# Reordered GpSimd and SP lists in an attention and two-layer MLP kernel

### What does this kernel compute?

```python
# q, k, v: 2 x 8 heads x 768 x 64; proj: 64 x 6; two layers with w_in 512 x 2048, w_out 2048 x 512
q_bucket = np.sum(((q @ proj) > 0) * 2 ** np.arange(6), axis=-1)      # k_bucket alike
scores = np.where(q_bucket[..., :, None] == k_bucket[..., None, :], scale * q @ k.T, -1e9)
attn = softmax(scores) @ v
x = attn.transpose(0, 2, 1, 3).reshape(1536, 512)
h = x @ w_in;  x = np.where(h > 0, h, np.exp(np.minimum(h, 0)) - 1) @ w_out
h = x @ w2_in; out = (s * np.maximum(h, 0) ** 2 + b) @ w2_out
```

### What does the change do?

Four lists are reordered; the work itself is the same. SP: the copies for k, x and q, the loads of qk and w, and the writing (put_inv) and fetching (get_inv) of the reciprocals change places; the w slot of pair i+1 is loaded in pair i, slot 0 before the first pair. GpSimd: the w split goes from behind v to the place of the first x split, the first x split behind the second third, the second x split behind the v split. TensorE: `counts` stands behind both transposes of its unit. ScalarE and VectorE: `onehot` and `penalty` stand behind both splits of the transposed halves.

```diff
--- before.py
+++ after.py
@@ -307,33 +307,32 @@
                 sp.dma_start(x_main[n][low, :], x_second[low, :]).then_inc(second_moved[n], 16)
 
             def pair(i, prev=True, nxt=True, after=True):
-                if prev:
-                    get_inv(i, -1)
                 copy_k(2 * i + 1, 1)
                 if prev:
                     move_second(i - 1, 0)
+                    get_inv(i, -1)
+                put_inv(i, 0)
                 load_v(2 * i + 1)
-                load_w(0, i, 0, i)
-                put_inv(i, 0)
-                get_inv(i, 0)
                 if nxt:
                     copy_q(2 * i + 2, 0)
                 if prev:
                     move_second(i - 1, 1)
+                get_inv(i, 0)
                 if after:
                     load_qk(2 * i + 4, 0)
+                if nxt:
+                    load_w(0, i + 1, 0, i + 1)
                 put_inv(i, 1)
-                get_inv(i, 1)
                 if nxt:
                     copy_k(2 * i + 2, 0)
                 move_first(i, 0)
+                get_inv(i, 1)
                 put_inv(i, 2)
                 if nxt:
                     load_v(2 * i + 2)
-                get_inv(i, 2)
-                if nxt:
                     copy_q(2 * i + 3, 1)
                 move_first(i, 1)
+                get_inv(i, 2)
                 if after:
                     load_qk(2 * i + 5, 1)
                 put_inv(i, 3)
@@ -347,6 +346,7 @@
             load_qk(2, 0)
             copy_q(1, 1)
             load_qk(3, 1)
+            load_w(0, 0, 0, 0)
             pair(0, prev=False)
             with sp.Fori(1, PAIRS - 2) as i:
                 pair(i)
@@ -435,16 +435,16 @@
 
             def pair(i, prev=True, nxt=True):
                 split_third(i, 0)
-                if prev:
-                    split_x(i - 1, 0)
+                split_w(at(wa_hi, i), at(wa_lo, i), i, 0, i + 1)
                 if nxt:
                     split_qk(2 * i + 2, 0)
                 split_third(i, 1)
                 if prev:
-                    split_x(i - 1, 1)
+                    split_x(i - 1, 0)
                 split_third(i, 2)
                 split_v(2 * i + 1, 1)
-                split_w(at(wa_hi, i), at(wa_lo, i), i, 0, i + 1)
+                if prev:
+                    split_x(i - 1, 1)
                 if nxt:
                     split_qk(2 * i + 3, 1)
                 split_third(i, 3)
@@ -610,12 +610,12 @@
                         pe.wait_ge(k_copied, 16 * head)
                     scores(u + AHEAD, (k + AHEAD) % UNITS)
                 transpose_probs(i, u, k, 0)
+                transpose_probs(i, u, k, 1)
                 if follows and t == CODE_A:
                     counts(head, 0)
                 if follows and t == CODE_B:
                     buckets_out(2 * head + 1)
                     counts(head, 1)
-                transpose_probs(i, u, k, 1)
                 if third == 0 and not (first and k < 2 * HT):
                     times_v(i, k // HT - 2, range(4, TILES))
                 if third != 0 and not (first and k < HT):
@@ -723,9 +723,9 @@
                 if k < UNITS - 1 or more:
                     exp(u + 1, (k + 1) % UNITS)
                 split_hi(i, u, k, 0)
+                split_hi(i, u, k, 1)
                 if (k < TILES or more) and t in (CODE_A, CODE_B):
                     onehot(head, par, t - CODE_A)
-                split_hi(i, u, k, 1)
                 if more and t == SCALE_UNIT:
                     scale_q(head + 1, 1 - par, i + 1 + k // TILES)
                 if more and t == ROUND_UNIT:
@@ -850,10 +850,9 @@
                     row_minimum(u + AHEAD, (k + AHEAD) % UNITS)
                 if third != 0:
                     split_lo(i, u, k, 0)
+                    split_lo(i, u, k, 1)
                 if follows and t in (CODE_A, CODE_B):
                     penalty(head, par, t - CODE_A)
-                if third != 0:
-                    split_lo(i, u, k, 1)
                 if follows and t == SIGN_B:
                     write_bits(head)
 
```

### What did one profiled run look like?

How to read it: one execution, slowest core, us unless ns; L and a number is a source line. 1 busy time by engine, 2 the same in 40 slices (tenths; PEclk the granted TensorE clock), 3 DMA queues, 4 the chain that set the end, 5 groups by cost and what they waited for, 6 DMA issues and landing times.

```text
span 809.0 us, 12158 instructions
## 1 busy us (share of the span) xinstructions
PE 769.8 (95%) x3800; PEld 643.8 (80%) x3800; DVE 406.1 (50%) x688; ACT 344.8 (43%) x657; POOL 287.7 (36%) x230
## 2 busy tenths in 40 slices
PE   8897988888898999999999999999999999999998
PEld 6786877777777888888888888888888888888886
DVE  4886777777787756424333442334233433333323
ACT  6986877876787622223222322123212222221221
POOL 3567686777857858200000056672000000000000
PEclk9999999999999999999999999999999999999999
DMA  5565746656555334200000022330000100010001
GB/s 145 122 142 128 161 101 153 138 120 143 133 121 125 61 89 135 66 1 1 0 1 1 0 62 93 104 103 2 1 0 1 52 0 0 0 52 0 0 0 52
DMA packets 46312, 52.77 MB, mean 65 GB/s; under 512 B 8912, under 2 KB 34768, under 8 KB 46288
## 3 DMA queue, kind: packets, MB, share of 16 engines
q1 hardware_dynamic: 46064, 52.13, 25.9%
q10 hardware_dynamic: 224, 0.33, 0.2%
HBM read 32.73 MB, written 3.19 MB: 44 GB/s over the span
## 4 chain that ended last, share of the span: by engine, by line
PE 67%; DMA 11%; POOL 8%; issue 7%; SPq 4%; DVE 1%; POOLq 1%; ACT 0%; ACTq 0%; DVEq 0%
PE h_ps L576 32%; PE acc L594 32%; DMA w_raw<-x_second 6%; DMA inv_dram<-row_inv 4%; POOL kt L385 3%; POOL x_other L405 2%; SPq L306 1%; POOL wa_hi L429 1%; POOL pt_hi L395 1%; SPq L259 1%; POOL xt_hi L408 1%; POOL pt_lo L397 1%; DMA planes_raw<-planes_dram 0%; SPq L299 0%; PE pt_ps L542 0%
## 5 line engine op out<-in xcount | busy, mean ns | idle before, releaser
L770 ACT ACTIVATE r_sb<-h_ps 128x512 f32<-128x512 f32 x96 | 57.4, 598 | 367.3 <-PE h_ps L576 367.3
L910 DVE TENSOR_SCALAR g_sb<-e_sb,sb_scale 128x512 f32<-128x512 f32 x48 | 27.8, 580 | 158.3 <-ACT e_sb L773 158.3
L804 DVE TENSOR_REDUCE row_min<-s_ps 128x1 f32<-128x768 f32 x96 | 91.4, 953 | 30.9 <-PE s_ps L529 30.8
L542 PE MATMUL pt_ps<-cst,probs 128*128 128x128 f32 x576 | 89.7, 278 | 13.2 <-DVE pt_lo L811 12.0
L908 DVE SCALAR_TENSOR_TENSOR g_sb<-e_sb,h_ps 128x512 f32<-128x512 f32 x48 | 33.0, 687 | 137.1 <-ACT e_sb L773 136.6
L542 PEld LDWEIGHTS pt_ps<-cst,probs 128*128 128x128 f32 x576 | 66.7, 140 | 29.7 <-DVE pt_lo L811 19.8
L693 ACT ACTIVATE probs<-s_ps,row_min 128x768 f32<-128x768 f32 x96 | 86.8, 904 | 2.8 <-DVE row_min L804 0.9
L576 PE MATMUL h_ps<-xt_hi,wa_lo 128*128 (+1 forms) x192 | 74.7, 389 | 0.0
L576 PE MATMUL h_ps<-xt_lo,wa_hi 128*128 (+1 forms) x192 | 74.7, 389 | 0.0
L576 PE MATMUL h_ps<-xt_hi,wa_hi 128*128 (+1 forms) x192 | 74.7, 389 | 0.0
L576 PE MATMUL h_ps<-xt_hi,wb_hi 128*128 (+1 forms) x192 | 74.7, 389 | 0.0
(11 more groups left out here) (93 smaller groups left out, 1603.2 us busy)
## 6 DMA issues: line engine op xcount, KB each, us to landing
qt<-kt SPq DMA_DIRECT2D x45, 192.0 KB, 4.3
w_raw<-w_in_dram SPq DMA_DIRECT2D x32, 256.0 KB, 2.8
w_raw<-w_out_dram SPq DMA_DIRECT2D x32, 256.0 KB, 2.9
all_inv<-inv_dram SPq DMA_DIRECT2D x32, 192.0 KB, 4.1
raw<-qk_dram SPq DMA_DIRECT2D x15, 384.0 KB, 3.9
raw_v<-v_dram SPq DMA_DIRECT2D x16, 192.0 KB, 3.7
out_dram<-o_sb SPq DMA_DIRECT2D x12, 256.0 KB, 2.1
kt<-kt SPq DMA_DIRECT2D x15, 192.0 KB, 4.6
```

The source lines that it names most:

```text
L542: last = nc.tensor.transpose(pt_ps[n][:, r * P:(r + 1) * P], probs[k % 2][:, (n * HT + r) * P:(n * HT + r + 1) * P], ident)
L804: nc.vector.tensor_reduce(row_min[:, k:k + 1], s_ps[k % 2][:, :, 0:HALF], AX.XY, ALU.min).then_inc(min_done, 1)
```

### What were the times without the change?

| | before |
|---|---|
| median of 3 runs | 808.53 us (808.24 to 809.97) |
| profiled execution | 810.82 us, span 809.0 us |
| PE busy over the span | 769.8 us (95%) |
| DVE, ACT, POOL busy | 406.1, 344.8, 287.7 us |
| granted TensorE clock | 1.0 of full speed |
| one pair, 182.95 to 217.65 us: busy PE, ACT, DVE, POOL | 29.91, 26.96, 26.00, 25.29 us of 34.70 |
| POOL wa_hi L429, wa_lo L431 (a w split), in that pair | 1.03, 2.40 us |
| POOL x_other L405, xt_hi L408, xt_lo L410 (an x split), in that pair | 1.01, 0.51, 1.00 us |
| POOL x_other L405 waiting for DMA x_second, 80 to 305 us | 48.4 us, 14 times |
| ACT pt_raw L681 waiting for POOL pt_lo L397, 80 to 305 us | 38.6 us, 18 times |
| PE prep_ps L498 waiting for POOL kt L385, 80 to 305 us | 11.9 us, 10 times |
| PE pt_ps L542 waiting for DVE pt_lo L811, 80 to 305 us | 8.8 us, 22 times |

### What happened to the run time?

The kernel now needs 3.0% less time.

The changed kernel takes 784.87 us (782.37 to 785.48, 4 runs); the kernel before took 808.91 us (808.24 to 809.97, 4 runs). The ratio is 0.970, with a 95% interval of 0.967 to 0.972: 24 us less. The profiled execution took 782.37 us, its span is 780.6 us, 28.4 us under the span before; it was the fastest of the four, and the profiled one before (810.82 us) was above its median, so the traces differ by more than the 24 us.

The account below looks back on a forecast made before the run. The prediction took a ring of waits through GpSimd and SP, not TensorE, to set the attention part's pace. 2.2 + 0.8 = 3.0 us a pair, about 18 us off in all, gave 791 us, range 782 to 805.

Parts of the forecast that it names:

- the sum: Attention part: 2.2 + 0.8 = 3.0 us a pair; six full pairs, lighter first and last, about 18 us off.
- the ring: Attention part: chain of waits through GpSimd's kt subtraction, SP's reciprocal and x copies, and GpSimd's x split; pair 34.70 us.
- L385, the subtraction for the next head's kt, ends sooner, because x no longer stands before it.: GpSimd's list: free at about 193.5 us, before ScalarE's rounding, so the subtraction ends some 2.6 us earlier.
- The w split put there has its data a pair ahead.: GpSimd, before the first L385: a w split, 3.4 us busy, about 3.6 with gap, its data loaded a pair ahead.
- So the 2.2 us go.: TensorE's wait for GpSimd's kt subtraction, 2.2 us in a pair, was to vanish.
- Counts behind both transposes gives half of the 1.6 us a pair.: TensorE's wait in pt_ps for VectorE's pt_lo, 1.6 us a pair: about half to go, taken as 0.8 us.
- At most all 4.79 us idle of a pair could go.: Upper bound: all TensorE idle of seven pairs in the attention part, 33 us, giving 775 us.
- The danger that was named: Third reciprocal group 1 to 2 us late at VectorE, new ring, 1 us more a pair, 815 us; slower 0.10.

### Why was the prediction right, and where it missed?

The forecast was 791 us with a range of 782 to 805; 784.87 us were measured. The direction and the range held. The gain was 24 us where the sum had 18.

The main cause: in the kernel before, one ring through SP and GpSimd set the pace of the pairs of heads, at 34.7 us each, while TensorE had 29.9 us of work. SP stood until the reciprocals had landed before it issued the next copies of kt and x, GpSimd waited for x to land (57.9 us in all) before it came to the next head's kt, and SP's next copies waited for that kt. SP's and GpSimd's lists alone, reordered, bring 18.4 us (810.15 to 791.71 us on one chip), and a pair takes 31.4 us. With both parts of the change it takes 30.5 us, and GpSimd waits 8.2 us for x. The order of counts, onehot and penalty brings nothing alone (810.45 against 810.15 us) and some 7 us once the ring is gone.

"L385, the subtraction for the next head's kt, ends sooner, because x no longer stands before it." Right: before, GpSimd began L385 2.6 and 3.4 us after ScalarE had rounded; after, it idles 1.80 and 0.96 us until the rounding. TensorE's 14.0 us of waits for it are gone. The forecast took them as 2.2 us a pair.

"The w split put there has its data a pair ahead." Right, and it is a condition: with GpSimd's list changed alone and w loaded as late as before, the kernel took 817.88 us, 0.9% more than before. GpSimd then waited 57.0 us for w, as long as it had for x.

"So the 2.2 us go." This step missed, and what it missed is SP's own order. The prediction told the ring as one of GpSimd and SP, but its sum took the whole gain of the ring from GpSimd's new order and the early w, and gave the rest of SP's order no term except as a danger. GpSimd's order with w loaded early, and SP's other items left as they were, took 803.73 us, only 6.4 us less than before: TensorE's wait for L385 was gone, and it waited 11.3 us for the kt copy instead. With the rest of SP's order too it took 791.71 us on the same chip, 12.0 us less. How these 12.0 us divide was not run. Most of it seems to come from kt copies that no longer stand behind SP's wait for the reciprocals' write: with only the two kt copies (and the x move behind each) put back behind that wait, the changed kernel went from 784.16 to 793.45 us on one chip, 9.3 us, and TensorE waited 9.9 us for the kt copy. The kt copies also landed sooner, in a median of 3.7 us in the changed kernel against 4.6 us before and 4.5 us with them put back. That the sum still came out within its range is in part luck: what it took from GpSimd's order came only together with SP's.

The rows were there before the change. SP's chain of waits in the kernel before (start us, us, what; the write of the reciprocals, L292 their fetch, L266 the kt copy, then the x copy):

```profile
184.89 3.22 DMA inv_dram<-row_inv
...
188.28 0.32 SPq L292
...
188.85 0.48 SPq L266
...
190.12 4.43 DMA w_raw<-x_second
```

TensorE's waits had 4.0 us for that kt copy, and the sum had no term for them.

The Trainium skill, in DMA: Bandwidth & Descriptors, under Rules for kernel authors, says for the overlap of a transfer with compute to "Issue the DMA early, do compute, wait on its semaphore late". The traces agree, with SP's other transfers in the place of compute: the 1.5 KB write of reciprocals took a median of 3.8 us to land in the changed kernel, which has other items between write and fetch; where the fetch stood right behind the write, SP stood for up to 7.12 us (GpSimd's order with the early w), and putting the kt copies back behind that wait cost the 9.3 us. The Trainium skill, on the same page, under Anatomy of one DMA, puts the fixed part of a transfer that GpSimd issues at about 2 us, mostly the receipt of the write; the transfers here are issued by SP, with others under way, and their median is nearly twice that.

"Counts behind both transposes gives half of the 1.6 us a pair." Under-sized: of TensorE's 12.0 us of waits in pt_ps, where it transposes, 11.5 went. Part of it was given back, since TensorE now waits 7.7 us for VectorE's x.

"At most all 4.79 us idle of a pair could go." Right as a bound: 1.2 us of idle time is left in a pair. It is a bound on idle time only; TensorE's busy time in the pair fell as well, from 29.91 to 29.27 us, for which the prediction had no term.

The danger that was named, reciprocals fetched so late that VectorE is held, did come, but small and in another place. It was feared for the third group, behind the q copy that waits for L385. In the pairs that have this copy the third group was never held; it was held once, 1.9 us, in the last pair, which has none. The first group was held by its fetch in six of the eight pairs, for 0.2 to 1.3 us, and the second once, for 1.2 us, 6.2 us in all; before the second VectorE also idled 4.0 us in five pairs with no releaser in the trace. TensorE waited 7.7 us behind the first two groups. With the first group fetched ahead of the q copy the wait went to the second group: TensorE still waited 9.4 us.

### What carries over to other kernels?

In a list that is worked in order, an item is as late as the longest wait before it: between a transfer and the item that waits for its landing belongs everything that does not need it, above all what the busiest engine asks for next. Swapping two items on the consumer's side helps only if the new first one's data are issued early enough on the producer's side; one half of such a change can be worth nothing or slow the kernel, so judge the halves together. While a ring outside an engine sets the pace, removing that engine's own small waits buys nothing; redo it once the ring is open.

### What did the runs show of the hardware?

Some gaps of TensorE cost more than their length. With GpSimd's list and the early w, gaps of 3.35, 2.73 and 3.80 us before a score matmul were followed by 6 us at a mean granted clock of 0.57, 0.53 and 0.58, so for most of the time at 1.2 GHz instead of 2.4; behind the last of them the score matmuls stood 0.32 us apart against 0.17. Over that whole kernel the mean clock was 0.987, against 0.999 in the changed one, whose longest listed wait is 1.4 us. The length of the gap alone does not say whether the clock falls: with the kt copies put back behind the fetch, gaps of 1.93, 1.75, 1.36 and 1.21 us were followed by 6 us at 1.00, and gaps of 1.85 and 1.77 us by 6 us at 0.72; with GpSimd's list alone changed, a gap of 3.48 us was followed by 6 us at 1.00, and one of 3.40 us by 6 us at 0.74. The Trainium skill, TensorE: Matmul & The Clock Gate, Part 1: The HAM clock gate, says that "the default state is throttled, and activity releases the throttle"; the trace agrees in that the clock fell around a gap and rose again under work.

Chips differed. The kernel before took 808.9 to 810.2 us on some and 819.9 us on another; the changed kernel with the kt copies put back behind the fetch of the reciprocals took 793.45 us on one and 806.03 us on that other. There TensorE waited 15.8 us instead of 9.9 for the kt copy, and the mean granted clock was 0.989 instead of 0.995. The kt copies landed in nearly the same median, 4.6 and 4.5 us, the reciprocals' writes in 4.3 and 4.0 us, the slowest of these in 6.8 and 5.3 us. What makes that chip slower was not found.

The 1.5 KB write of reciprocals took 2.3 to 5.7 us to land in the kernel before and 1.9 to 7.1 us with GpSimd's list and the early w, with other transfers under way. Ahead of the kt copy in the middle of a pair, 3.1 to 3.4 us passed from the write to the fetch where only a load of q and k stood before it (kernel before), and 4.3 to 7.2 us where the 512 KB of a w slot did. But elsewhere in the kernel before a write behind a load of q and k took 3.9 to 5.2 us, and one behind a w slot 4.5 to 5.8 us. No run moved the write alone, and the ranges overlap, so whether it is late for what stands before it stays open.
